# GpSimd adds the two parts of x in place, and the residual is transposed in one pass per block

**Trace summary.** How to read it: one execution, slowest core, us unless ns; L and a number is a source line. 1 busy time by engine, 2 the same in 40 slices (tenths; PEclk the granted TensorE clock), 3 DMA queues, 4 the chain that set the end, 5 groups by cost and what they waited for, 6 DMA issues and landing times.

```text
span 671.6 us, 24044 instructions
## 1 busy us (share of the span) xinstructions
PE 620.4 (92%) x11188; PEld 597.3 (89%) x11188; DVE 392.1 (58%) x609; ACT 177.6 (26%) x306; POOL 96.7 (14%) x110
## 2 busy tenths in 40 slices
PE   2588589999998999999998999999999999999995
PEld 2588589999998999999998999999999999999994
DVE  4895485494768284475768285376766252352615
ACT  2203324223232132113223132213223132221313
POOL 2214633303003000303003000403002000000000
PEclk9999789999999999999999999999999999999998
DMA  9811552400301200210400300120000000000000
GB/s 243 247 51 52 164 157 80 120 8 10 124 4 43 89 1 27 70 41 3 107 26 11 122 1 26 38 73 3 2 26 2 24 11 14 1 1 25 2 24 23
DMA packets 13331, 35.27 MB, mean 53 GB/s; under 512 B 1584, under 2 KB 7984, under 8 KB 11888
## 3 DMA queue, kind: packets, MB, share of 16 engines
q1 hardware_dynamic: 9776, 29.01, 15.2%
q10 hardware_dynamic: 3456, 4.72, 2.0%
HBM read 29.01 MB, written 4.72 MB: 50 GB/s over the span
## 4 chain that ended last, share of the span: by engine, by line
PE 80%; DVE 10%; issue 3%; ACT 2%; DMA 2%; POOL 1%; SPq 0%; DVEq 0%; ACTq 0%; POOLq 0%
PE ps L697 80%; DVE gate L670 3%; DMA w<-in_w_dram 2%; DVE rk L539 1%; DVE at L594 1%; DVE hid L619 1%; DVE rk_next L539 1%; DVE wp L539 1%; ACT x2s L429 1%; DVE us L632 1%; POOL st L412 1%; POOL st L415 1%; DVE xf L647 0%; DVE xf L651 0%; ACT gate L429 0%
## 5 line engine op out<-in xcount | busy, mean ns | idle before, releaser
L697 PE MATMUL ps<-us,ch 128*128 128x256 f32 x1296 | 167.1, 283 | 1.4 <-DVE us L632 0.8
L697 PE MATMUL ps<-hid,ch 128*128 128x256 f32 x1296 | 166.8, 283 | 0.0
L697 PEld LDWEIGHTS ps<-us,ch 128*128 128x128 f32 x1296 | 157.1, 188 | 4.8 <-DVE us L632 2.0
L697 PEld LDWEIGHTS ps<-hid,ch 128*128 128x128 f32 x1296 | 157.2, 188 | 1.5
L619 DVE SCALAR_TENSOR_TENSOR hid<-ps,hid 128x512 fp32r<-128x512 f32 x72 | 49.8, 691 | 136.5 <-ACT hid L488 136.5
L488 ACT ACTIVATE hid<-ps 128x512 fp32r<-128x512 f32 x72 | 42.8, 596 | 154.8 <-PE ps L697 154.8
L594 DVE COPY_PREDICATED at<-masks,ps 128x512 f32<-128x512 uint8 (+1 forms) x72 | 65.3, 911 | 23.8 <-PE ps L697 23.8
L670 DVE SCALAR_TENSOR_TENSOR gate<-xf,cw,gate 128x256 f32<-128x256 f32 x144 | 73.2, 556 | 2.9 <-ACT gate L504 2.0
L697 PE MATMUL ps<-rk 48*64 48x32 f32 x2240 | 52.3, 251 | 10.9 <-issue 8.4
L697 PEld LDWEIGHTS ps<-rk 48*64 48x64 f32 x2240 | 48.9, 171 | 15.0 <-issue 13.0
L412 POOL TENSOR_TENSOR st<-st,wp 112x192 f32<-112x192 f32 x40 | 24.8, 621 | 210.0 <-ACT ds L429 202.7
(11 more groups left out here) (72 smaller groups left out, 614.6 us busy)
## 6 DMA issues: line engine op xcount, KB each, us to landing
rk<-in_rk_dram SPq DMA_DIRECT2D x7, 896.0 KB, 6.0
vs<-in_v_dram SPq DMA_DIRECT2D x12, 384.0 KB, 7.2
out_dram<-gate ACTq DMA_DIRECT2D x24, 192.0 KB, 3.3
rk_next<-in_rk_dram SPq DMA_DIRECT2D x5, 896.0 KB, 6.1
w<-in_w_dram SPq DMA_DIRECT2D x7, 448.0 KB, 7.3
gate<-in_moe_w_ch_dram SPq DMA_DIRECT2D x6, 384.0 KB, 3.3
xf<-in_moe_w_ch_dram SPq DMA_DIRECT2D x6, 384.0 KB, 3.2
w_next<-in_w_dram SPq DMA_DIRECT2D x5, 448.0 KB, 7.4
```

Source lines behind the costliest of these rows:

```text
L697: return nc.tensor.matmul(out, lhsT, rhs, start=start, stop=stop, skip_group_check=True, **kw)
```

**Timings so far.**

- time before, median of 3 runs: 673.71 us (673.36 to 677.86)
- time of the profiled execution: 673.79 us
- its span: 671.6 us
- TensorE matmul (PE) busy: 620.4 us, 92%, 11188 instructions
- VectorE (DVE) busy: 392.1 us, 58%
- ScalarE (ACT) busy: 177.6 us, 26%
- GpSimd (POOL) busy: 96.7 us, 14%, 110 instructions
- chain that ended last: PE 80%, DVE 10%, issue 3%, ACT 2%, DMA 2%, POOL 1%
- transposing passes of x (PE): 144, 272 ns each in the record, 21.6 us busy

**Computes.**

```python
batch, n_heads, seq, head_dim = (4, 8, 768, 48)
d_model, d_tok, d_ch = 384, 256, 1536

def _attn_ref(r, k, v, w, u):
    ...
    for t in range(S):
        kt, vt, rt, wt = (k[:, :, t], v[:, :, t], r[:, :, t], w[:, :, t])
        cur = np.einsum('bhd,bhe->bhde', u[None] * kt, vt)
        y[:, :, t] = np.einsum('bhd,bhde->bhe', rt, state + cur)
        state = wt[:, :, :, None] * state + np.einsum('bhd,bhe->bhde', kt, vt)

def _moe_ref(x, w_tok1, w_tok2, w_ch1, w_ch2):
    xt = x.transpose(0, 2, 1)
    h = np.maximum(xt @ w_tok1, 0.0) @ w_tok2
    u = x + h.transpose(0, 2, 1)
    h2 = np.maximum(u @ w_ch1, 0.0) @ w_ch2
    return u + h2

def _moe2_ref(x, w_val, conv_w, w_out):
    # gate_pre: causal convolution of x over 5 taps
    gate = 1.0 / (1.0 + np.exp(-gate_pre))
    return gate * (x @ w_val) @ w_out
```

**Modification.** A tensor `x_sum` in plain fp32 is laid over the high half of `xs`: it is taken first and given back, and `xs` is taken at the same address. Once the last token product of G1 has read `xs`, GpSimd adds the high and the low part into it, in three additions of 128 x 768 elements per batch: the first stands in the program at G1.0.1, the two others at U.0.0. In U, TensorE first does the products of all blocks of a PSUM bank, waits for the addition that it needs, and then takes one transposing pass per block of 128 x 128, two per column block, where it took four. Where two column blocks share a bank, only the first one starts it.

```diff
@@ -230,6 +230,9 @@
         homes = [home_of_a_super_unit(ctx, 0)]
         with ExitStack() as early:
             homes += [home_of_a_super_unit(early, 1), home_of_a_super_unit(early, 2)]
+
+        with ExitStack() as joined:
+            x_sum = joined.enter_context(nc.sbuf_tensor("x_sum", [P, UNITS, DM], F32))
         xs = sb("xs", [P, 2, UNITS, DM], F32R)
         h1 = sb("h1", [P, 2, FT // P, DM], F32R)
         hid = sb("hid", [P, 2, 2, 2 * TT], F32R)
@@ -272,6 +275,7 @@
         st_decayed, st_done = sem("st_decayed"), sem("st_done")
         y_half, y_done = sem("y_half"), sem("y_done")
         xh_done, xl_done = sem("xh_done"), sem("xl_done")
+        x_joined = sem("x_joined")
         mm_done = sem("mm_done")
         ring_free = [sem("ring_free0"), sem("ring_free1")]
         h1_hi, u_hi = sem("h1_hi"), sem("u_hi")
@@ -414,6 +418,13 @@
                         pool.wait_ge(st_decayed, states_until(s, q) - s // SUPERS)
                         nc.gpsimd.tensor_tensor(new, new, ds[0:RD, q], ALU.add).then_inc(st_done, 1)
 
+            def join_x(b, j):
+
+                need(pool, mm_done, ring_filled(RING_USE[(b, "G1", 0, 1)]))
+                units = slice(2 * j, 2 * j + 2)
+                nc.gpsimd.tensor_tensor(x_sum[:, units, :], xs[:, HI, units, :].bitcast(F32),
+                                        xs[:, LO, units, :].bitcast(F32), ALU.add).then_inc(x_joined, 1)
+
             pool.wait_ge(u_in, 16)
             for kind, n, name in PROGRAM:
                 if kind == "weight":
@@ -422,6 +433,11 @@
                     weigh(n)
                 elif kind == "att" and name == "D":
                     states(n)
+                elif kind == "dense" and name == ("G1", 0, 1):
+                    join_x(n, 0)
+                elif kind == "dense" and name == ("U", 0, 0):
+                    join_x(n, 1)
+                    join_x(n, 2)
 
         @block.scalar
         def _(act):
@@ -834,22 +850,22 @@
                 elif kind == "U":
                     ready = RING_USE[(b, "G1", 0, 1)]
                     need(pe, ring_free[ready % 2], ring_read(ready))
-                    for dt in range(DT):
-                        if dt == 2:
-                            use = RING_USE[(b, "U", j, 1)]
+                    for n, dts in enumerate((range(2), range(2, DT))):
+                        use = RING_USE[(b, "U", j, n)]
+                        if n:
                             need(pe, ring_free[use % 2], ring_read(use - 2))
-                        bank = ps[:, RING + use % 2, dt % 2 * TT:(dt % 2 + 1) * TT]
-                        rows = (lambda a, kt: h1[:, a, kt, dt * P:(dt + 1) * P],
-                                lambda a, kt: wcols("tok2", a, kt * S + j * TT, TT))
-                        hi_terms(bank, range(FT // P), *rows, True, True)
-                        lo_terms(bank, range(FT // P), *rows, True, False)
-                        for sc in range(2):
-                            for part in (HI, LO):
-                                ins = mm(bank[:, sc * P:(sc + 1) * P],
-                                         xs[:, part, 2 * j + sc, dt * P:(dt + 1) * P].bitcast(F32), ident[:, :],
-                                         False, is_transpose=True)
-                        if dt:
-                            ins.then_inc(mm_done, 1)
+                        banks = {dt: ps[:, RING + use % 2, dt % 2 * TT:(dt % 2 + 1) * TT] for dt in dts}
+                        for dt in dts:
+                            rows = (lambda a, kt: h1[:, a, kt, dt * P:(dt + 1) * P],
+                                    lambda a, kt: wcols("tok2", a, kt * S + j * TT, TT))
+                            hi_terms(banks[dt], range(FT // P), *rows, True, dt == dts[0])
+                            lo_terms(banks[dt], range(FT // P), *rows, True, False)
+                        need(pe, x_joined, since(b, TILES, j + 1))
+                        for dt in dts:
+                            for sc in range(2):
+                                ins = mm(banks[dt][:, sc * P:(sc + 1) * P], x_sum[:, 2 * j + sc, dt * P:(dt + 1) * P],
+                                         ident[:, :], False, is_transpose=True)
+                        ins.then_inc(mm_done, 1)
                 elif kind == "C1":
 
                     half = [(ps[:, RING + use % 2, f * TT:(f + 1) * TT], range(DT), lambda a, kt: us[:, a, kt, :],
```

**Estimate beforehand.** The prediction took TensorE to bound the U stage. From 673.7 us, 5.85 us saved in transposing passes and 4.2 us lost through slowed VectorE taps gave -1.65 us, so 672.0 us, with a range of 667.0 to 676.5 us.

**After the run.** The edit cost 1.7% of the run time.

The changed kernel took 684.51 us (median of four executions, 683.15 to 686.49), the kernel before 673.54 us (673.00 to 677.86). The ratio is 1.0167, with a 95% interval of 1.0132 to 1.0201: slower by 1.7%, or 11.0 us. The prediction was 672.0 us, with a range from 667.0 to 676.5 us. One execution of one kernel in the experiments, the one without additions, ran at a mean granted clock of 0.59 (the clock that TensorE was given, as a share of its full speed) and took 970.35 us; it is left out of that kernel's median.

The account below looks back on a forecast made before the run.

Parts of the forecast that it names:

- 5.85 us saved on TensorE: U stages: 72 transposing passes fewer save 7.8 us, of which 1.95 us in the middle trips count as lost.
- 4.2 us lost: VectorE's taps beside GpSimd's additions delay TensorE after G1 of batches 1, 2 and 3: 3 x 1.4 us.
- the price of a tap beside GpSimd: Taps before M.2.0 and S.2.0: 0.79 us each while GpSimd adds, 0.41 us alone; about four, 1.5 us more.
- the delay arrive at O: TensorE starts O at 247.99, right behind VectorE's S at 247.73, so VectorE's delay passes on almost whole.
- the 1.4 us that the prediction had: Delay passed from VectorE's taps to TensorE at O, after G1 of each of batches 1, 2 and 3.
- The saving: U stages: six of twelve transposing passes go in each of 12 stages, 0.65 us a stage; 5.85 us off the path.
- the saving of the second of the three U stages: Three middle trips: the second U stage lies beside a chain stretch on VectorE, so 1.95 us count as lost.
- The reversal that the prediction named: Six taps and the S subtractions are slowed too, 3 us per batch, and the time ends at 676.9 us.
- The chance of 0.09 for slower by over 1%: Whole kernel: 0.09 for slower by over 1%, beside 0.79 for within 1% and 0.12 for faster by over 1%.

**Why the prediction was wrong.**

The prediction named the right loser and mis-sized the loss. It said 672.0 us: 5.85 us saved on TensorE, 4.2 us lost because GpSimd's additions slow VectorE's taps (the scalar_tensor_tensor instructions of the causal convolution, each with two inputs in SBUF). Measured were 684.51 us against 673.54 us before.

**The main cause.** GpSimd's long additions stop VectorE's taps. A tap reads two tensors in SBUF, and when it starts beside one of the GpSimd additions, which read SBUF as well, it lasts until that addition ends. VectorE's queue behind it is late, and TensorE waits for it. With the same twelve additions moved behind the taps the kernel took 669.22 us; with the additions left out (and the low part of x with them) it took 666.58 us; with the additions kept and the saved passes put back it took 690.44 us, 16.6 us above the kernel before (673.83 us in those runs). What decides the time is where the additions stand and how long each of them is, not their number of elements and not the new U stage.

The single instructions show how the taps wait. The first row is a tap alone in the timeline before, the others are from the timeline after:

```profile
241.67 0.48 DVE L670 SCALAR_TENSOR_TENSOR gate<-xf,cw,gate 128x256 f32<-128x256 f32 x1
...
244.49 1.99 POOL L425 TENSOR_TENSOR x_sum<-xs 128x768 f32<-128x768 f32 x1 [36.61 <-PE ps L713]
244.69 2.07 DVE L686 SCALAR_TENSOR_TENSOR gate<-xf,cw,gate 128x256 f32<-128x256 f32 x1
246.45 1.98 POOL L425 TENSOR_TENSOR x_sum<-xs 128x768 f32<-128x768 f32 x1
246.69 2.02 DVE L686 SCALAR_TENSOR_TENSOR gate<-xf,cw,gate 128x256 f32<-128x256 f32 x1
248.39 2.01 POOL L425 TENSOR_TENSOR x_sum<-xs 128x768 f32<-128x768 f32 x1
...
249.10 1.58 DVE L686 SCALAR_TENSOR_TENSOR gate<-xf,cw,gate 128x256 f32<-128x256 f32 x1
```

Each of the three taps that meet an addition ends some 0.28 us behind the end of that addition. Against the 0.48 us of a tap's record alone they lose 1.59, 1.54 and 1.10 us, together 4.2 us a batch; the taps' row of the page gives the same, 12.6 us for three batches. (Neighbouring records overlap, so that taps alone follow each other every 0.40 us.)

The Trainium skill, page "SBUF — State Buffer", section "Who interferes with whom", says that a VectorE instruction with two SBUF inputs contends with a GpSimd instruction that reads SBUF, and not with one that only writes it. The Trainium skill, page "SBUF — State Buffer", section "Summary: rules for kernel authors", says that the second one to issue is fully blocked until the first finishes. This case agrees on all three: the taps above; the 671.44 us with every addition cut into eight, though GpSimd was then busy 47.2 us in place of 24.1 us; and the 668.05 us with memsets in place of the additions (a kernel that leaves the residual out), beside which pairs of taps took their usual 1.00 us.

**The step that failed: the price of a tap beside GpSimd.** I took 7.13 us for nine taps, 0.79 us each, and charged four taps 0.38 us more each, 1.5 us a batch. Measured were 4.2 us a batch, on three taps. That mean mixes two kinds of neighbour. Most of that stretch of the trace before ran beside GpSimd's state updates of 0.6 to 0.8 us, and a single instruction of 2.10 us lay at its end. The taps there, one by one, held the answer already (timeline before):

```profile
205.38 2.13 DVE L670 SCALAR_TENSOR_TENSOR gate<-xf,cw,gate 128x256 f32<-128x256 f32 x1
```

This one tap ended 0.27 us behind the GpSimd instruction of 2.10 us that began at 205.14. The new additions take 2.0 us each, so the right price was this tap's: three additions in a row, three taps with some 1.7 us more each, 5 us a batch at most, of which 4.2 us came. With that price alone the prediction's own sum would have been 673.7 - 5.85 + 12.6 = 680.5 us, already beyond its range; of the other 4 us the clock cost an estimated 3.5 us in the profiled execution (below).

**Where TensorE waits.** The prediction let the delay arrive at O, the output product, alone. It arrived earlier. The low part of h, which VectorE writes behind the taps, frees the bank of PSUM (where TensorE writes its results) that the third block of V, the product before O, needs. It ended at 249.18 us in the trace after, and TensorE waited 2.66 us for it, then 1.04 us more at O. Two gaps of 3.7 us together, in place of the 1.4 us that the prediction had, make up most of the 4.04 us that the first stretch from G1 to U.0 with additions beside taps lost.

**A term that the sum lacked: the clock.** In the trace after, two of the three stretches from G1 to U.0 with additions beside taps fell below the full clock once TensorE had stood still. Windows of 5 us of that trace, in the second of these stretches (length, PE busy and instructions, granted clock, DMA share, GB/s):

```profile
400.00:405.00 5.00, 2.33 (x20) 1.00 0.00 0
405.00:410.00 5.00, 4.79 (x76) 0.52 0.00 0
410.00:415.00 5.00, 5.00 (x84) 0.80 0.22 77
```

0.52 is near the lower level, 1.2 of 2.4 GHz, for nearly all of that window. The stretch took 21.25 us where the first one took 19.21 us at the full clock, so the clock cost 2.04 us there. The third such stretch, of the fourth batch, lost 5.49 us where the first lost 4.04 us, so there it cost an estimated 1.45 us. The other executions give the same picture: the mean granted clock of the changed kernel was 0.970 to 0.978 in all four, that of the kernel before 0.980 to 0.992 in twelve. It isn't the main cause: with 18 matmuls put into the wait, whose results nobody reads, the stretch of the third batch kept the clock and took 19.23 us, but the kernel still took 683.02 us, and the gain of 1.5 us isn't resolved by the intervals. The drop doesn't come every time: with the second transposing pass put back, the same stretch took 19.23 us at the full clock.

**The saving was right, and a little small.** The prediction had 5.85 us. Without the additions the kernel was 7.25 us faster than before, and with them the passes were worth 5.9 us. The prediction counted the saving of the second of the three U stages of a batch (U.1) as lost, and that held in the trace with the additions moved: from U.1 to U.2 50.67 us, against 50.69 us before. What came on top lies between U.0 and U.1 of the second batch, 40.21 us after the change in place of 42.04 us, where only 0.65 us of passes went. The trace before has a gap of 1.01 us on TensorE there, with no releaser that the profile shows, and the trace after has none. Why it went isn't shown, and with the 18 matmuls in the wait this piece took 41.01 us.

**The range.** The reversal that the prediction named, six taps and S slowed to 3 us a batch and 676.9 us, had the right direction. It too was computed from the mean of 0.79 us, and the upper bound of 676.5 us even lay below it. The chance of 0.09 for slower by over 1% was far too small for a term whose price came from a mixed mean.

**What stays open.** The first U.0 began 0.97 us later after the change than before, and among the other kernels' traces this start varies from 98.25 to 102.83 us. How much of the 11.0 us lies there can't be told from single traces.

**What to carry to other kernels.**

Before work goes to GpSimd, list the VectorE instructions with two SBUF inputs that will run beside it, and price each meeting at up to the full length of one GpSimd instruction, read from single instructions and not from a mean. Then place the work where VectorE reads PSUM, or where its delay holds nobody up (669.22 us here), or cut it short (671.44 us here) where it can't be moved: eight short additions in place of a long one kept GpSimd busy twice as long, and the taps lost an eighth (1.5 us in place of 12.6 us). A mean of a group that mixes short and long neighbours is no price for a long one.

**What the runs showed of the hardware that was not expected.**

- The loss by a meeting went by the length of the single GpSimd instruction: 96 additions of 128x96, 528 ns each, cost the taps 1.5 us in all, and 12 additions of 128x768, 2032 ns each, cost them 12.6 us. I had expected some 5.4 us for the short ones.
- The short additions waited as well: 0.54 us beside a tap, 0.39 us beside an instruction that reads PSUM.
- GpSimd's memsets, 1.38 us each, cost the taps beside them nothing.
- A short VectorE instruction can lose the most in proportion: a multiplication of 112x64 went from 0.22 to 1.85 us beside an addition.
- One execution of the kernel without additions ran at a mean granted clock of 0.59 and took 970.35 us, where its others took 665.84 to 670.93 us.
